# Attention steps in pairs, issued as one burst on TensorE, in a fused attention and two-layer gated network

## The chip, the cores and the metric

The kernel runs on one core of a Trainium2 chip, in one launch. The metric is the device time of that core in microseconds (us), as the median of three runs. All inputs start in the chip's memory and the result is written back there.

## What is computed

The input is q, k and v for 4 batches x 8 heads x 576 positions x 64. Two attentions are added: one over positions averaged by four (144 x 144 scores, repeated back to 576), and one over a band of 7 positions.

```python
q_d = q.reshape(B, H, Sd, 4, D).mean(axis=3)          # k_d, v_d alike; Sd = 144
out_up = np.repeat(softmax(q_d @ k_d.T / 8) @ v_d, 4, axis=2)
mask = np.abs(pos[:, None] - pos[None, :]) < 4
out_local = softmax(np.where(mask, q @ k.T / 8, -1e9)) @ v
x = (out_up + out_local)                              # to 2304 tokens x 512
h = x @ w_in;   x = (h * sigmoid(h)) @ w_out          # 512 -> 2048 -> 512
h = x @ w2_in;  out = elu(h) @ w2_out                 # the same sizes
```

The two layers are done in split precision: each float32 operand is scaled by a power of two and written as a high and a low float16 part, and three float16 products (high x high, high x low, low x high) are summed.

## The kernel before

**Tiles.** The 2304 tokens are cut into eight tiles of 288 for layer one and six of 384 for layer two. A tile of layer one has 32 places. In each of the places 0 to 15, TensorE does one hidden block (`pe_hidden`, 12 float16 matmuls of 288 columns, L760). In each of the places 16 to 31 it does a quarter of one output block (`pe_out1`, 12 such matmuls, L811; output block d has the places 16 + 4d to 19 + 4d). After hidden block f, ScalarE does its tanh (L770) and the high part of block f - 1 (`act_high`, L777), and VectorE the gate (`dve_gate1`, L787) and the low part of f - 1 (`dve_low`, L797). The hidden blocks alternate between two PSUM banks, so `pe_hidden` of f waits until the gate of f - 2 is done.

**Attention.** It is done in steps: a unit of two head pairs and half a sequence is two pooled steps (72 rows, scores of 72 x 144) and three local steps (96 rows, scores of 96 x 102 for two blocks of queries). Ten steps (two units) make the tokens of one tile. The first ten are done alone, in the opening. The ten of tile t + 1 are done in the places of tile t, for t = 0 to 6; tile 7 has none. A step is: scores on TensorE (`pe_scores`, L249 pooled, L256 local, float32, 64 x 64 or 64 x 96 parts of the array), row maxima on VectorE (`dve_stats`, L333 and L335, or L339 and L344), exponentials on ScalarE (`act_exp`, L355 or four of L361), reciprocal sums on VectorE (`dve_recip`, L374 and L376), normalising on GpSimd (`pool_norm`, L383), transposes on TensorE (`pe_turn`, L273 or L276), their copy to SBUF by ScalarE (`act_turned`, L394), values on TensorE (`pe_values`, L294 or L302), and taking the result on VectorE (`dve_values`, L405 or L420). In odd tiles VectorE also pools k (L317, with q in L313), and GpSimd pools v (`pool_v`, L430, L431, L435) from rows that SyncE loads (L916), one pair at a time through one buffer.

**Slots.** A slot k holds the scores of step k, the normalising of k - 1, the transposes and the exponentials, and the values of step k - 3. There are 13 slots. In tiles 1 to 6 a slot has two places: values and scores in the first, transposes, copy and exponentials in the second, from place 1 on. In tile 0 all of slot k stands in place 16 + k. The scores and the values of every step have a PSUM bank of their own kind and overwrite the step before, so each waits for the reader of the step before it.

**Weights.** Each weight has one scale. For it, the largest magnitudes of its 8 chunks are found (`act_weight_sum`, L588, on ScalarE, or `dve_weight_max`, L561, on VectorE), combined (`dve_weight_top`, L567), spread over the partitions by a TensorE product (L607), and turned into a scale (`dve_weight_scale`). Then each chunk gets its high part on ScalarE (`act_weight_hi`, L595) and its low part on VectorE (`dve_weight_lo`, L600). The first weight's scale is made in the opening; its chunks 4 to 7 and the whole of the second weight are handled in tile 0, at the places that lists name:

```python
HI0_AT, LO0_AT = [None] * 4 + [0, 2, 4, 6], [None] * 2 + [0, 2, 4, 6, 8, 10]
SEEN1_AT, TOP1_AT, SPREAD1_AT = [None, 1, 3, 5, 7, 8, 10, 9], 11, 13
HI1_AT, LO1_AT = [14, 15, 17, 19, 21, 23, 25, 27], [15, 16, 18, 20, 22, 24, 26, 28]
```

Output block d of tile 0 needs the low parts of chunk 2d at its first quarter and of chunk 2d + 1 at its third.

**Tokens.** After its last step, VectorE takes the maximum over the next tile's tokens (L700), TensorE spreads it (L607, after place 28), and VectorE and ScalarE scale and split the tokens (L708 to L737).

## Time and profile before

| | us |
|---|---|
| median of 3 runs | 917.59 (916.58 to 918.79) |
| the profiled execution | 918.51 |
| its span | 916.7 |
| TensorE matmuls busy | 886.7 (97%) |
| VectorE, ScalarE, GpSimd busy | 499.3, 473.3, 104.4 |
| granted TensorE clock, mean | 0.996 |

The span runs from the first instruction to the last of the profiled execution. L numbers are lines of the kernel. An engine's busy time overlaps with that of the others. The chain that ended last lies on TensorE for 86% of the span.

### The profile page before, as it was taken

The page shows a single profiled execution, that of the slowest core. Times are in us where ns is not written, and L with a number is a line of the kernel's source. Part 1 is how long each engine was busy: PE and PEld are TensorE (multiplying, and loading weights), DVE is VectorE, ACT ScalarE, POOL GpSimd, SP SyncE. Part 2 cuts the span into 40 slices and gives each one's busy share as a digit, 9 for nine tenths or more (in the row PEclk, how much of TensorE's full clock was granted, in tenths as well). Part 3 has the DMA queues.
Part 4 walks back from the last instruction along what each step waited for, and adds up shares of the span by engine and source line. Part 5 has one row for each costly group of instructions (what it writes and reads, how often), then busy time and mean ns, then how long its engine had stood idle before and what let it go on. Part 6 is the DMA issues. An engine that isn't in the chain of part 4 may idle for free.

```text
span 916.7 us, 17649 instructions
## 1 busy us (share of the span) xinstructions
PE 886.7 (97%) x6615; PEld 585.9 (64%) x6615; DVE 499.3 (54%) x1203; ACT 473.3 (52%) x1303; POOL 104.4 (11%) x139
## 2 busy tenths in 40 slices
PE   6798899999999999999999999999999999999998
PEld 4565677777777777777777865455465564554553
DVE  5886667375484675763744657146165173371540
ACT  4886647567565474562743556144164272361540
POOL 5202323012041012320110000000000000000000
PEclk9999999999999999999999999999999999999999
DMA  9902231613412223110000400000000000000000
GB/s 250 303 26 72 81 132 46 203 45 96 136 40 74 61 67 112 31 38 14 2 2 1 184 1 1 24 12 1 24 11 11 23 0 11 23 0 23 13 1 34
DMA packets 26534, 51.09 MB, mean 56 GB/s; under 512 B 1952, under 2 KB 9312, under 8 KB 26464
## 3 DMA queue, kind: packets, MB, share of 16 engines
q1 hardware_dynamic: 26464, 50.16, 17.3%
q8 instruction: 44, 0.72, 0.3%
q14 instruction: 26, 0.21, 0.1%
HBM read 45.43 MB, written 4.72 MB: 55 GB/s over the span
## 4 chain that ended last, share of the span: by engine, by line
PE 86%; ACT 4%; DVE 3%; issue 3%; DMA 2%; SPq 1%; POOL 0%; ACTq 0%; DVEq 0%
PE psum L760 37%; PE psum L861 20%; PE psum L811 20%; PE psum L302 2%; PE psum L256 2%; DMA region<-in_w_in 2%; PE psum L276 2%; PE psum L249 1%; PE psum L294 1%; ACT prob L355 1%; ACT prob L361 1%; ACT g_words L777 1%; ACT region L595 1%; DVE region L600 1%; PE psum L273 1%
## 5 line engine op out<-in xcount | busy, mean ns | idle before, releaser
L760 PE MATMUL psum<-xs_words,region 128*128 128x288 f16 (+1 forms) x2688 | 392.6, 303 | 2.0 <-DVE gs L787 1.6
L760 PEld LDWEIGHTS psum<-xs_words,region 128*128 128x128 f16 x2688 | 257.9, 98 | 121.2 <-issue 7.7
L811 PE MATMUL psum<-g_words,region 128*128 128x288 f16 x1536 | 206.0, 289 | 3.5 <-DVE region L600 3.5
L861 PE MATMUL psum<-region,g_words 128*128 128x512 f16 x864 | 188.3, 379 | 0.0
L811 PEld LDWEIGHTS psum<-g_words,region 128*128 128x128 f16 x1536 | 147.2, 99 | 43.8 <-issue 4.0
L861 PEld LDWEIGHTS psum<-region,g_words 128*128 128x128 f16 x864 | 84.5, 98 | 100.2
L842 DVE TENSOR_SCALAR region<-region 128x384 f32<-128x384 f32 x96 | 34.6, 360 | 136.5 <-ACT region L833 136.5
L383 POOL TENSOR_TENSOR prob<-prob,stat 96x408 f32<-96x408 f32 (+1 forms) x80 | 64.7, 809 | 360.2 <-DVE stat L376 360.2
L833 ACT ACTIVATE region<-psum,x_scl 128x384 f32<-128x384 f32 x96 | 55.9, 582 | 61.9 <-PE psum L760 61.9
L361 ACT ACTIVATE prob<-g_words,stat 96x102 f32<-96x102 f32 x192 | 70.5, 372 | 4.2 <-DVE stat L344 4.1
L797 DVE SCALAR_TENSOR_TENSOR g_words<-gs,g_words 128x288 f16<-128x288 f32 x128 | 70.5, 551 | 0.0
L394 ACT ACTIVATE prob_t<-psum 102x384 f32<-102x384 f32 (+1 forms) x80 | 36.2, 453 | 65.0 <-PE psum L276 42.4
L870 ACT ACTIVATE region<-psum,x_scl 128x512 f32<-128x512 f32 x18 | 12.3, 683 | 111.0 <-PE psum L861 111.0
L848 DVE SCALAR_TENSOR_TENSOR region<-region,x_scl 128x384 f32<-128x384 f32 x96 | 59.4, 619 | 11.6 <-ACT g_words L777 0.5
L770 ACT ACTIVATE act<-psum,x_scl 128x288 f32<-128x288 f32 x64 | 32.1, 502 | 62.9 <-PE psum L760 62.9
L737 ACT ACTIVATE xs_words<-x_all,x_scl 128x288 f16<-128x288 f32 (+5 forms) x30 | 22.5, 801 | 67.5 <-DVE x_scl L716 67.4
L777 ACT ACTIVATE g_words<-gs 128x288 f16<-128x288 f32 x128 | 56.1, 438 | 1.3 <-DVE gs L787 1.3
L797 DVE SCALAR_TENSOR_TENSOR g_words<-region,g_words 128x384 f16<-128x384 f32 x96 | 53.0, 552 | 0.0
L777 ACT ACTIVATE g_words<-region 128x384 f16<-128x384 f32 x96 | 50.4, 525 | 2.2 <-DVE region L848 2.2
L787 DVE SCALAR_TENSOR_TENSOR gs<-xs_words,psum 128x288 f32<-128x288 f32 x64 | 29.0, 453 | 38.6 <-ACT xs_words L770 38.4
L787 DVE SCALAR_TENSOR_TENSOR gs<-act,psum 128x288 f32<-128x288 f32 x64 | 28.9, 451 | 32.3 <-ACT act L770 32.0
L834 ACT ACTIVATE region<-psum 128x384 f32<-128x384 f32 x96 | 46.5, 484 | 0.0
(81 smaller groups left out, 748.7 us busy)
## 6 DMA issues: line engine op xcount, KB each, us to landing
x_all<-in_w_out SPq DMA_DIRECT2D x16, 512.0 KB, 7.7
x_all<-in_w_in SPq DMA_DIRECT2D x16, 512.0 KB, 4.1
region<-in_w_out SPq DMA_DIRECT2D x10, 512.0 KB, 7.5
region<-in_v_win SPq DMA_DIRECT2D x16, 306.0 KB
region<-in_k_t SPq DMA_DIRECT2D x8, 582.0 KB, 5.2
region<-in_q_t SPq DMA_DIRECT2D x16, 288.0 KB, 3.5
out<-region SPq DMA_DIRECT2D x18, 256.0 KB, 2.0
region<-in_w_in SPq DMA_DIRECT2D x8, 512.0 KB, 18.0
```

Of the source, the lines that this page charges most:

```text
L361: last = act.activation(prob[0:QB, s % 2, KW * n:KW * n + KW], s_sb[0:QB, s % 2, n, :], ACT.Exp, bias=stat[0:QB, s % 2, 0, n:n + 1], accum ...
L383: pool.tensor_tensor(own, own, stat[0:rows, s % 2, 3, 0:n].unsqueeze(2).broadcast_to([rows, n, w]), ALU.mult).then_inc(normed, 1)
L394: act.activation(prob_t[0:rows, s % 2, 0:w], psum[0:rows, pt_bank, 0:w], ACT.Copy).then_inc(turned_sb, 1)
L760: mm = pe.matmul(dst, w[:, a, f // FG, c, P * (f % FG):P * (f % FG) + P], xs[:, b, c, :], start=(c == 0 and (a, b) == (0, 0)), stop=(c == ...
L777: act.activation(g[:, 0, f, :], gs[:, f % 2, :], ACT.Copy, scale=HSHIFT / 2 if layer == 0 else 1.0).then_inc(g_hi, 1)
L787: dve.scalar_tensor_tensor(out=gs1[:, f % 2, :], in0=act1[f % 2], scalar=1.0, in1=psum[:, h_bank1[f % 2], 0:TILE1], op0=ALU.add, op1=ALU.m ...
L797: dve.scalar_tensor_tensor(out=g[:, 1, f, :], in0=gs[:, f % 2, :], scalar=HSHIFT / 2 if layer == 0 else 1.0, in1=g[:, 0, f, :], op0=ALU.mu ...
L811: mm = pe.matmul(dst, w_out1_parts[:, a, d, f, :], g1[:, b, f, :], start=(f == 0 and (a, b) == (0, 0)), stop=(f == FC - 1 and (a, b) == PA ...
L833: act.activation(act2[:, f % 2, :], src, ACT.Exp, scale=x_col(HINV)).then_inc(acted, 1)
L834: act.activation(rel2[:, f % 2, :], src, ACT.Relu, scale=HSHIFT).then_inc(acted, 1)
L848: dve.scalar_tensor_tensor(out=gs2[:, f % 2, :], in0=own, scalar=x_col(GSCL), in1=rel2[:, f % 2, :], op0=ALU.mult, op1=ALU.add).then_inc(h ...
L861: mm = pe.matmul(dst, g2[:, b, f, P * o:P * o + P], w_out2_parts[:, a, f, :], start=(f == 0 and (a, b) == (0, 0)), stop=(f == FC - 1 and ( ...
```

## The change

The scores of two steps, s and s + 1, go to the two halves of the same banks and are issued together; so are the values of two steps. What reads them waits for the second of the two (`mate`). `act_exp` of a pooled step also waits until VectorE has read the scores of its mate, since both lie in one bank. The opening keeps its single steps. The slots are replaced by a plan that names the place of each operation. In tiles 1 to 6: scores of pair p at place 2 + 4p, both exponentials one and two places later, reciprocals one more, transposes and copies at the places 7, 8, 11, 12, 15, 16, 19, 20, 23, 24, values of pair p at place 10 + 4p, taken one place later. The pooling of q and k moves from ahead of place 0 to place 0, and from place 6 to place 4. On GpSimd the two v poolings of a unit stand together ahead of the normalising of the steps 0 and 2. Tile 0 starts its attention at place 12 instead of 16.

The second weight has two scales, one for the chunks 0 to 3 (output blocks 0 and 1) and one for 4 to 7. In the opening one weight maximum moves from ScalarE to VectorE, the rest move by slots, 4 small matmuls are added before the spread, and ScalarE splits the tokens before the second weight's first sum instead of after it. The spread of the tokens' maximum in tile 0 moves from place 28 to 29, and that maximum is made in parts.

```diff
+        def mate(s, first):
+            return s if first else s | 1
+        def column0(s, first):
+            return 0 if first else BANK // 2 * (s % 2)
...
-            back = 2 if first else 1
-            if not (first and s < back):
-                done, di = (u, i - back) if i >= back else (u - 1, STEPS + i - back)
...
+            if first and s >= 2:
+                wait_scores_read(pe, base, s - 2)
+            if not first and s % 2 == 0:
+                wait_scores_read(pe, base, s - 2)
+                wait_scores_read(pe, base, s - 1)
...
-            if not (first and s == 0):
+            if (first and s > 0) or (not first and s % 2 == 0):
                 pe.wait_ge(o_used, STEPS * u + i)
...
-            dve.wait_ge(scored, step + 1)
+            dve.wait_ge(scored, step + 1 + mate(s, first) - s)
...
+            if i < DSTEPS and mate(s, first) > s:
+                v, _, e = unit_of(base, s + 1)
+                if e < DSTEPS:
+                    act.wait_ge(raw_max, DSTEPS * v + e + 1)
+                else:
+                    act.wait_ge(masked, LSTEPS * v + e - DSTEPS + 1)
...
-            dve.wait_ge(valued, step + 1)
+            dve.wait_ge(valued, step + 1 + mate(s, first) - s)
...
-        WARM_START, WARM_SLOT, WARM_SPLIT = 9, 0, 10
+        WARM_START, WARM_SLOT, WARM_TURN, WARM_SPLIT = 9, 0, 4, 10
...
+        Plan = namedtuple("Plan", "scores turn values stats recip take pool exp evict")
+        def by_pair(places, after=(0, 0)):
+            return [places[k // 2] + after[k % 2] for k in range(SEG)]
+        def planned(bursts, turned, pool, exp):
+            scores, following, values = (by_pair(bursts[n:]) for n in range(3))
+            turn = by_pair(bursts[1:], turned)
+            return Plan(scores, turn, values, scores, [e + 1 for e in exp], by_pair(bursts[2:], (1, 1)), pool, exp, turn)
+        STEADY_BURSTS = [2, 6, 10, 14, 18, 22, 26]
+        STEADY = planned(STEADY_BURSTS, (1, 2), [0, 4], by_pair(STEADY_BURSTS, (1, 2)))
+        OPENING = Plan(scores=by_pair([12, 15, 18, 21, 24]), turn=[15, 16, 18, 19, 21, 22, 23, 24, 26, 27],
+                       values=by_pair([17, 21, 22, 25, 27]), stats=by_pair([12, 15, 18, 21, 24]),
+                       recip=[14, 15, 17, 18, 20, 21, 23, 24, 26, 27], take=by_pair([18, 21, 23, 25, 28]), pool=[9, 13],
+                       exp=[13, 14, 16, 17, 19, 20, 22, 22, 25, 26], evict=[15, 16, 18, 20, 21, 22, 23, 25, 26, 27])
...
+        def pe_attention(pe, t, hf, place):
+            base, plan = 2 * t + 2, plan_of(t)
+            for s in steps_at(plan.turn, place):
+                pe_turn(pe, base, s, False)
+            for s in steps_at(plan.values, place):
+                pe_values(pe, base, s, False, hf)
+            for s in steps_at(plan.scores, place):
+                pe_scores(pe, base, s, False, hf)
+        def dve_attention(dve, t, hf, place):
+            base, plan = 2 * t + 2, plan_of(t)
+            for r in steps_at(plan.pool, place):
+                dve_pool(dve, base, r, False, hf)
+            for s in steps_at(plan.recip, place):
+                dve_recip(dve, base, s, False)
+            for s in steps_at(plan.stats, place):
+                dve_stats(dve, base, s, False, hf)
+            for s in steps_at(plan.take, place):
+                dve_values(dve, base, s, False)
+        def act_attention(act, t, place):
+            base, plan = 2 * t + 2, plan_of(t)
+            for s in steps_at(plan.evict, place):
+                act_turned(act, base, s, False)
+            for s in steps_at(plan.exp, place):
+                act_exp(act, base, s, False)
...
+        MAX_BY_DVE = [(0, 0), (0, 2), (0, 4), (0, 6), (0, 7), (1, 4), (1, 5)]
...
+        SCALED = [(0, 0, WCH), (1, 0, HALF_CH), (1, HALF_CH, WCH), (2, 0, WCH), (3, 0, WCH)]
...
-        HI0_AT, LO0_AT = [None] * 4 + [0, 2, 4, 6], [None] * 2 + [0, 2, 4, 6, 8, 10]
-        SEEN1_AT, TOP1_AT, SPREAD1_AT = [None, 1, 3, 5, 7, 8, 10, 9], 11, 13
-        HI1_AT, LO1_AT = [14, 15, 17, 19, 21, 23, 25, 27], [15, 16, 18, 20, 22, 24, 26, 28]
+        HI0_AT, LO0_AT = [None] * 4 + [1, 2, 5, 9], [None] * 2 + [1, 2, 5, 7, 8, 10]
+        SEEN1_AT = [None, 0, 2, 3, 16, 17, 15, 19]
+        TOP1_AT, SPREAD1_AT, SCALE1_AT = [6, 20], [7, 20], [7, 20]
+        HI1_AT, LO1_AT = [11, 12, 15, 18, 20, 21, 23, 25], [14, 16, 18, 20, 22, 23, 26, 27]
...
-        MAX_SLOT = {0: 6, 2: 7, 4: 8, 6: 9}
-        SUM_SLOT = {1: 6, 3: 7, 5: 8, 7: 9}
+        MAX_SLOT = {0: 6, 2: 7, 4: 9, 6: 9, 7: 10}
+        SUM_SLOT = {1: 6, 3: 7, 5: 9}
...
                 if t == 0:
+                    places(0, OPENING.take[-1] - FC)
+                    dve_part_max(dve, 1, 0)
+                    places(OPENING.take[-1] - FC, FC)
+                    for part in range(1, len(TOKEN_PARTS)):
+                        dve_part_max(dve, 1, part)
+                    dve_parts_max(dve, 1)
...
+                for s in range(SEG):
+                    if s % 2 == 0 and s < PAIRS and t % 2 == 1:
+                        for j in range(2):
+                            pool_v(pool, base, s // 2, j, False)
+                    pool_norm(pool, base, s, False)
```

## Rows read from the trace of the kernel before

**Rows 1.** Busy time by stage, TensorE: stretch, length, busy (instructions), granted clock, DMA share, GB/s.
```profile
43.02:121.51 78.49, 67.94 (x574) 0.96 0.27 88
121.51:491.32 369.81, 366.95 (x3427) 1.00 0.20 62
183.06:244.44 61.38, 61.21 (x574) 1.00 0.33 102
368.20:429.94 61.74, 61.12 (x573) 1.00 0.11 31
491.32:538.58 47.26, 47.26 (x388) 1.00 0.23 90
```

**Rows 2.** Chain of waits in order of time, tile 1: start, length, what.
```profile
149.08 0.40 PE psum L249 x4
...
151.06 0.33 PE psum L276 x4
151.39 1.47 PE psum L760 x12
152.87 0.48 PE psum L302 x8
153.35 0.53 PE psum L256 x8
153.87 1.58 PE psum L811 x12
155.45 0.25 PE psum L273 x4
...
157.17 0.40 PE psum L294 x8
```

**Rows 3.** TensorE in order of time, opening and tile 1: start, length, line, tiles, shapes, count.
```profile
6.46 1.24 PE L249 MATMUL psum<-g_words,q_pool 64*72 64x144 f32 x8
...
17.86 0.76 PE L249 MATMUL psum<-g_words,q_pool 64*72 64x144 f32 x4
...
133.76 0.41 PE L273 MATMUL psum<-ident,prob 72*72 72x72 f32 x4
```

**Rows 4.** ScalarE in order of time, tile 1, place 6, with idle time before.
```profile
133.97 0.50 ACT L770 ACTIVATE act<-psum,x_scl 128x288 f32<-128x288 f32 x1 [1.51 <-PE psum L760]
...
134.70 0.39 ACT L394 ACTIVATE prob_t<-psum 72x288 f32<-72x288 f32 x1
134.99 0.37 ACT L361 ACTIVATE prob<-g_words,stat 96x102 f32<-96x102 f32 x1
...
136.45 0.49 ACT L770 ACTIVATE xs_words<-psum,x_scl 128x288 f32<-128x288 f32 x1
```

**Rows 5.** VectorE in order of time, tile 3, around the pooling at place 6.
```profile
259.04 1.34 DVE L317 TENSOR_REDUCE g_words<-region 128x288 f32<-128x1152 f32 x1
260.30 0.44 DVE L787 SCALAR_TENSOR_TENSOR gs<-xs_words,psum 128x288 f32<-128x288 f32 x1
...
261.38 0.57 DVE L339 SCALAR_TENSOR_TENSOR g_words<-psum,region 96x408 f32<-96x408 f32 x1
...
262.48 0.15 DVE L374 TENSOR_SCALAR stat<-stat 96x4 f32<-96x4 f32 x1
```

**Rows 6.** ScalarE in order of time, tile 0: the tanh of the blocks 3 and 5.
```profile
50.53 0.49 ACT L770 ACTIVATE xs_words<-psum,x_scl 128x288 f32<-128x288 f32 x1
...
54.05 0.50 ACT L770 ACTIVATE xs_words<-psum,x_scl 128x288 f32<-128x288 f32 x1
```

**Rows 7.** VectorE in order of time, tile 0: a low part of the second weight.
```profile
72.63 1.28 DVE L600 SCALAR_TENSOR_TENSOR region<-x_all,w_scl,region 128x1024 f16<-128x1024 f32 x1
```

**Rows 8.** TensorE in order of time, tile 0.
```profile
74.05 2.37 PE L811 MATMUL psum<-g_words,region 128*128 128x288 f16 x11 [3.15 <-DVE region L600]
...
114.94 0.49 PE L607 MATMUL psum<-ident,x_scl 128*128 128x128 f32 x2 [2.92 <-DVE x_scl L700]
115.27 6.25 PE L811 MATMUL psum<-g_words,region 128*128 128x288 f16 x36
```

280 lines of the change are left out of this document (142 added, 138 removed).

## The prediction, made before the changed kernel ran

> **What bounds the kernel now.** I read busy time by stage first [rows 1]: in the tiles 1 to 6 TensorE is busy for 366.95 of 369.81 us. Then the chain of waits [rows 2]: it steps there from TensorE group to TensorE group. So what counts is TensorE's own time, and its stalls. By stage: tile 7, which has no attention, takes 47.26 us; tile 2 takes 61.38, tile 5 (odd, with the pooling of k) 61.74; tile 0, from its first block at 43.02 to 121.51, takes 78.49. Ten attention steps thus cost a quiet tile 61.38 - 47.26 = 14.12 us of TensorE. Tile 0 has on top of that 78.49 - 47.26 - 14.12 = 17.1 us of waiting and slow clock.
>
> **Part 1, pairs in the tiles 1 to 6, on TensorE.** [Rows 2] give what a step costs between blocks: values of a local step 0.48, scores of a local step 0.53, scores of a pooled step 0.40, values of a pooled step 0.40, a transpose 0.33 local and 0.25 pooled. A block of 12 takes 1.47 after a transpose but 1.58 after scores or values, so each burst costs another 0.11 at its end.
>
> What a second step of the same kind adds inside a burst is seen only in the opening [rows 3]: two pooled scores back to back take 1.24, one alone 0.76, so the second adds 0.48, at about half the speed (one alone is 0.47 busy in the tiles). At full speed that is 0.24 for 2 x 144 columns. By columns: pooled values 4 x 72 = 288 columns, 0.24; local values 4 x 96, 0.32; local scores 4 x 102, 0.34. I take these. The bounds are 0.24 for every kind, and the full price of rows 2 (0.40 to 0.53), in case nothing is shared.
>
> The new bursts:
> - place 2, pooled + pooled scores: 0.40 + 0.24 + 0.11 = 0.75
> - place 6, local + local scores: 0.53 + 0.34 + 0.11 = 0.98
> - place 10, values 0, 1, scores 4, 5: 0.40 + 0.24 + 0.53 + 0.24 + 0.11 = 1.52
> - place 14, values 2, 3, scores 6, 7: 0.48 + 0.32 + 0.40 + 0.34 + 0.11 = 1.65
> - place 18, values 4, 5, scores 8, 9: 0.48 + 0.24 + 0.53 + 0.34 + 0.11 = 1.70
> - place 22, values 6, 7: 0.40 + 0.32 + 0.11 = 0.83
> - place 26, values 8, 9: 0.48 + 0.32 + 0.11 = 0.91
>
> Sum 8.34. The ten transposes stay single: 4 x 0.25 + 6 x 0.33 = 2.98. Together 11.3 instead of 14.12: 2.8 us less a tile.
>
> A block after a burst pays 0.11, one after a transpose nothing [rows 2]. The Trainium skill (TensorEngine Tiling (Array Packing), Key Properties) says that changing the tiling mode, and not just the tile, drains TensorE; by it the toll is paid once for each kind in a burst, which is the sum above. The other reading, a toll at every step, is rival 3.
>
> **Part 2, what the other engines add in the tiles.** Here I follow the queues. Times are counted from the end of block 7, the block after the burst at place 6. ScalarE starts the tanh of a block 0.21 after its end (tanh at 133.97 [rows 4], the transposes behind the block at 133.76 [rows 3]). From rows 4: tanh and high part take 0.73, the copy 0.29 (local about 0.39), the four exponentials 1.46, after which the next tanh starts. So tanh 7 at 0.21, copy 0.94, exponentials of step 2 from 1.23 to 2.69, tanh 8 at 2.69. Its gate begins 0.53 later and takes 0.44 [rows 5], to 3.7. TensorE wants that gate for block 10, at 0.25 + 1.47 + 0.25 + 1.47 = 3.44. Before, a burst of about 1 us lay in between and covered this; now it does not: a stall of 0.25. At place 11, with local copies and transposes, 0.2. At place 3 the exponentials are pooled (two, not four) and nothing is late; from place 15 on no tanh follows. Even tiles: 0.45.
>
> VectorE has two row maxima at a burst place: 1.10 each for local steps (261.38 to 262.48) [rows 5]. At place 6 they end 3.8 after block 6's end, then gate 7 to 4.25, and block 9 wants it at 4.42: just covered. In odd tiles the pooling eats this cover. At place 0 it now follows gate 0 (which begins at 2.2 from the tile's start, ends 2.6), and q and k take 0.66 + 1.3 (the k part 1.3) [rows 5], to 4.6; the scores of place 2 want it at 4.45: 0.15. At place 4 it pushes gate 5 to 0.6 after TensorE wants it for block 7, and the maxima at place 6 then push gate 7 to 0.7 after block 9 wants it; the 0.25 of the even tiles hides in that. Odd tiles: 0.15 + 0.6 + 0.7 + 0.2 = 1.65.
>
> GpSimd does v poolings before the normalising of step 0 and 2. In odd tiles the first two can run in the tile before; the second two end some 3 us before the transpose of step 2 at place 11. SyncE's loads for the next tile wait for scores and values that now come earlier or within a place of before. Nothing is charged; if the rows of v come late, it is up to the 3 us of one load and pooling, in three tiles (9). After place 26, taking and the maximum over the tokens end about 0.8 before the spread after place 28.
>
> New tiles: even 47.26 + 11.3 + 0.45 = 59.0, odd 47.26 + 11.3 + 1.65 = 60.2. Six of them: 357.6, against 369.81 measured: **12.2 us less**. That the old stalls (tile 5's 0.36 over tile 2) go with it is in this difference.
>
> **Part 3, opening and tile 0.** One sum of 1.04 leaves ScalarE's path in the opening, but a maximum on VectorE and another order give part back: 0.4 less. The second weight's first sum, formerly hidden while the tokens' scale was made, now stands between the split and the first tanh: 1.05 more, since ScalarE sets the pace there [rows 6] (two places take 54.05 - 50.53 = 3.52; less two times 0.73, a sum and a high part take 1.03 each). There are 7 such chunks in the first 12 places instead of 10, so ScalarE catches up by place 7; then VectorE has a scale and three low parts of 1.2 [rows 7] close together at places 7, 8 and 10 and delays blocks 10 and 11 by 1.2 in all. Place 12 starts at 65.4, as against 64.3 before.
>
> From there: 20 places x 1.47 = 29.4; attention: 2.98 for the transposes, and bursts 0.75 (place 12), 0.98 (15), 0.88 (18, scores), 0.75 (17, values), 1.65 (21), 0.86 (22), 0.98 (24), 0.83 (25), 0.91 (27), 8.6 in all; two spreads 0.5. That is 106.9. Stalls: the transpose of step 0 at place 15 for its reciprocal on VectorE, 1.2; chunk 1's low part behind the sum of chunk 4 on VectorE, at place 18, 1.5; chunk 2's behind chunk 5's sum and two row maxima, at place 20, 1.6; values of steps 4 and 5 at place 22 for the taking of step 3, 0.9; the transpose of step 9 and its copy at place 27, 1.9 + 0.7 (exponentials, reciprocal, normalising and copy in a row); the split of the tokens 0.3. Sum 8.1, end at 115.0. The waits that this replaces are the 3.15 for the second weight, the 2.92 for the maximum, and the slow clock behind both [rows 8]. 121.5 - 115.0 = **6.5 us less**.
>
> The 36 matmuls after the idle 2.92 took 6.25 [rows 8] where three groups of 1.47 make 4.41, and tile 0's granted clock is 0.96 against 1.00 [rows 1]. If the stall at place 27 does the same, 1.7 is lost again; the bound is kept for the range. The Trainium skill (TensorE: Matmul & The Clock Gate, Part 1: The HAM clock gate) tells of the clock as two levels, the lower one after idling; if it fell at place 27 the sum would be 1.7 more.
>
> **Sum.** 12.2 + 6.5 = 18.7. Against the profiled execution's own 918.51 (span 916.7 and 1.8 around it) that is 899.8; the median of the runs is 0.9 lower than that execution, so **899** for the median.
>
> **Rivals.**
> 1. The covers hold everywhere: queues have a little more room than I count. Then no stalls in the tiles (3 x 0.45 + 3 x 1.65 = 6.3 less) and half of tile 0's 8.1 go: 899 - 10 = 889. For it: all my stalls in the tiles are under 0.75. Against: in tile 5 a pooling without a pair already cost 0.36. 0.17.
> 2. Tile 0 gains nothing: the second scale, the sums and the low parts on VectorE, and the last three steps in a row pace it as before. 899 + 6.5 = 905.5. For it: seven waits in a chain, each feeding the next. 0.17.
> 3. The toll is paid at every step, and pairing saves only the entry and the 0.11 of six bursts: some 1.1 a tile, not 2.8. 899 + 6 x 1.7 = 909. For it: nothing in a tile shows two steps in one burst. Against: rows 3. 0.08.
> 4. Slower than before: in the places 3 to 16 both exponentials of a pair stand ahead of a tanh that TensorE waits for, not one. Each pair then costs 1.46 + 0.29 more, three pairs in the hidden places, 5.3 us a tile against the 2.8 saved: 6 x (5.3 - 0.45) = 29 more, 928. It decides from 2.8 + 6.5 / 6 = 3.9 a tile. For it: two copies and eight exponentials in two places are 3.5 us, while two blocks and two transposes are 3.4. Against: they stand in two places, with a tanh between, and the burst after them gives 1.5 back. 0.04.
>
> The forecast itself: 0.54, with its own range 894 to 904.
>
> **Chances and range.** 8 in 10 needs rival 1's upper and rival 2 and 3's lower parts: 890 to 907. Two runs of this kernel that differ by less than 0.2% (1.8 us) can't be told apart. Faster 0.95, same 0.01, slower 0.04.
>
> **What would show it.** Stage lengths: even tiles 59.0, odd 60.2, tile 0 ending near 115. In TensorE's order: groups L249 x8, L256 x16 and, at place 10, L294 x16; a group of two local scores should start its successor 0.34 later than one. Waits of L760 on the gate (L787) of about 0.25 at block 10 in even tiles, and 0.6 and 0.7 at blocks 7 and 9 in odd tiles. In tile 0, no wait of 3 us before place 16, waits on L600 at the places 18 and 20, on L383 at 27. Wrong would be: bursts in which the second step costs as much as the first; tiles of over 61 us with L760 waiting for L787 in every pair; or a transpose in an odd tile that waits for GpSimd's v pooling.

## The result, and the profile after

The changed kernel takes **910.83 us** (median of 4 runs, 909.59 to 911.54) where the kernel before, run beside it, takes 917.78 (4 runs). The ratio is 0.9932, with a 95% interval of [0.9921, 0.9944]: 6.9 us faster. The forecast was 899.0 with a range of 890 to 907, so the sign was right, the size was nearly three times too large, and the time lies outside the range, near the figures of rivals 2 and 3.

The profiled execution took 909.59 (span 907.8), the fastest of the four; the median is 1.2 above it. Busy time by stage of the changed kernel, all engines: stretch, length, busy time and instructions of TensorE, its weight loads, VectorE, ScalarE and GpSimd, granted clock, DMA share, GB/s. The stretches are tile 0, tiles 1 to 6, and tile 7:

```profile
41.65:117.62 75.97, 63.59 (x574) 47.43 (x575) 54.95 (x132) 52.65 (x139) 12.80 (x13) 0.98 0.29 95
117.62:179.62 62.00, 59.56 (x572) 46.69 (x570) 38.83 (x101) 39.86 (x128) 14.48 (x19) 1.00 0.31 90
179.62:239.08 59.46, 59.45 (x575) 47.04 (x572) 34.34 (x102) 39.52 (x128) 10.37 (x14) 1.00 0.37 117
239.08:301.53 62.45, 60.04 (x574) 46.97 (x572) 43.36 (x107) 35.78 (x116) 14.06 (x19) 1.00 0.23 65
301.53:361.61 60.08, 59.40 (x572) 46.72 (x570) 38.81 (x101) 35.36 (x116) 13.04 (x16) 1.00 0.23 74
361.61:423.08 61.47, 59.30 (x572) 46.79 (x570) 37.97 (x99) 31.55 (x112) 12.35 (x16) 1.00 0.09 26
423.08:482.23 59.15, 59.14 (x572) 46.73 (x570) 33.69 (x97) 31.21 (x112) 7.84 (x10) 1.00 0.01 2
482.23:529.49 47.26, 47.26 (x388) 37.81 (x386) 27.95 (x51) 25.38 (x46) 0.00 (x0) 1.00 0.24 90
```

Beside [rows 1]: tile 2 went from 61.38 to 59.46 and tile 6 to 59.15, where 59.0 was forecast. But the odd tiles 1, 3 and 5 take 62.00, 62.45 and 61.47, longer than a tile before (tile 5 was 61.74), where 60.2 was forecast. TensorE's busy time fell everywhere to 59.1 to 60.0; in the odd tiles 2.2 to 2.4 us of idle time now stand beside it. Tiles 1 to 6 sum to 364.61 (before 369.81, forecast 357.6), and tile 0 ends at 117.62 (before 121.51, forecast 115.0; counted to the first matmul of tile 1, as here, the kernel before has 121.35). Tile 7 has not changed in length.

So the 9.8 us between the forecast for a profiled execution (899.8) and 909.59 are: odd tiles 5.3 (185.92 against 180.6), even tiles 1.7 (178.69 against 177.0), tile 0 and the opening 2.6, other 0.2.

The price of the bursts was right. The chain of waits of the changed kernel in tile 2, in order of time: start, length, what:

```profile
207.04 0.81 PE psum L319 x16
207.85 0.40 PE psum L265 x4
208.25 0.35 PE psum L272 x8
208.60 1.58 PE psum L850 x12
...
215.18 0.48 PE psum L319 x8
215.66 0.25 PE psum L311 x8
215.91 0.88 PE psum L272 x16
```

Two local values take 0.81 (forecast 0.48 + 0.32), pooled values behind local ones 0.25 (0.24), two local scores 0.88 (0.53 + 0.34), a local score behind a pooled one 0.35 (0.34), and the block behind a burst 1.58 again, as in [rows 2].

What stands in the odd tiles is a pair of waits that TensorE did not have before. TensorE in order of time in tile 3 (239 to 269 us) of the changed kernel: those of its block groups that waited for another engine, and the transposes ahead of two of them:

```profile
248.06 3.11 PE L850 MATMUL psum<-xs_words,region 128*128 128x288 f16 x24 [0.27 <-DVE gs L877]
...
255.19 0.41 PE L289 MATMUL psum<-ident,prob 72*72 72x72 f32 x4
256.52 3.11 PE L850 MATMUL psum<-xs_words,region 128*128 128x288 f16 x24 [0.92 <-DVE gs L877]
...
264.43 0.49 PE L292 MATMUL psum<-ident,prob 96*102 96x96 f32 x4
265.88 3.15 PE L850 MATMUL psum<-xs_words,region 128*128 128x288 f16 x24 [0.95 <-DVE gs L877]
```

They begin with the blocks 5, 9 and 13, each waiting for a gate (L877) on VectorE; the pair are the blocks 9 and 13. Block 9 starts 1.33 after the transpose ahead of it, where 0.25 is the undisturbed distance, and block 13 starts 1.45 after its transpose instead of 0.33. So the stalls of tile 3 are 0.23 (scores at place 2), 0.44 (block 5), 1.08 (block 9) and 1.12 (block 13). The expectations below were written with 1.02 and 1.08 for the last two. Forecast were 0.15 at place 2, 0.6 at block 7, 0.7 at block 9, and at block 13 nothing. Block 7 has no stall in tile 3; in the tiles 1 and 5 it has 0.29, and block 5 none.

What precedes block 13 is seen on VectorE and GpSimd together, changed kernel, tile 3, in order of time (L877 gate, L887 low part, L397 and L399 reciprocal; L453, L454, L458 v pooling, L406 normalising):

```profile
259.13 0.73 POOL L453 TENSOR_TENSOR region<-region 72x256 f32<-72x256 f32 x1 [3.15 <-DMA region<-in_v_rows]
259.49 0.46 DVE L877 SCALAR_TENSOR_TENSOR gs<-xs_words,psum 128x288 f32<-128x288 f32 x1 [1.36 <-ACT xs_words L860]
259.82 0.73 POOL L454 TENSOR_TENSOR region<-region 72x256 f32<-72x256 f32 x1
259.86 1.00 DVE L887 SCALAR_TENSOR_TENSOR g_words<-gs,g_words 128x288 f16<-128x288 f32 x1
260.62 0.82 POOL L458 TENSOR_TENSOR region<-region 72x256 f32<-72x256 f32 x1
260.79 1.51 DVE L397 TENSOR_SCALAR stat<-stat 96x4 f32<-96x4 f32 x1
261.41 0.86 POOL L406 TENSOR_TENSOR prob<-prob,stat 96x408 f32<-96x408 f32 x1
...
262.58 0.86 POOL L406 TENSOR_TENSOR prob<-prob,stat 96x408 f32<-96x408 f32 x1 [0.31 <-DVE stat L399]
262.81 0.95 DVE L887 SCALAR_TENSOR_TENSOR g_words<-gs,g_words 128x288 f16<-128x288 f32 x1
```

The low part of a hidden block takes 0.45 elsewhere (265.74 in the same tile) and 1.00 and 0.95 here, while GpSimd works; a reciprocal sum of four columns, 0.15 in [rows 5], takes 1.51: it ends at 262.30, 0.03 after GpSimd's chain of four. The gate, which reads one operand from PSUM, keeps its 0.46.

### The profile page after: what moved, and what is told of

Read it like the earlier page. It is cut to its first block, busy times and chain, and to the rows that moved or that the text cites. A ratio compares the mean times of both kernels' runs of the same rounds, so it can differ in the third digit from the quotient of the medians.

```text
span 907.8 us, 17669 instructions
## 1 busy us (share of the span) xinstructions
PE 873.0 (96%) x6621; PEld 585.7 (65%) x6621; DVE 504.5 (56%) x1215; ACT 469.0 (52%) x1299; POOL 104.2 (11%) x139
## 4 chain that ended last, share of the span: by engine, by line
PE 84%; DVE 8%; ACT 4%; issue 2%; POOL 1%; DMA 0%; SPq 0%; DVEq 0%; ACTq 0%; POOLq 0%
PE psum L850 36%; PE psum L953 21%; PE psum L901 19%; PE psum L319 2%; PE psum L272 2%; PE psum L292 2%; DVE g_words L887 1%; PE psum L265 1%; ACT prob L384 1%; DVE region L676 1%; PE psum L311 1%; POOL prob L406 1%; DVE g_words L334 1%; DVE gs L877 1%; DVE stat L397 1%
## 5 line engine op out<-in xcount | busy, mean ns | idle before, releaser
L850 PE MATMUL psum<-xs_words,region 128*128 128x288 f16 (+1 forms) x2688 | 388.7, 303 | 10.7 <-DVE gs L877 9.7
L901 PE MATMUL psum<-g_words,region 128*128 128x288 f16 x1536 | 202.4, 287 | 1.4 <-DVE region L676 1.4
L406 POOL TENSOR_TENSOR prob<-prob,stat 96x408 f32<-96x408 f32 (+1 forms) x80 | 65.6, 820 | 327.5 <-DVE stat L399 327.5
L887 DVE SCALAR_TENSOR_TENSOR g_words<-gs,g_words 128x288 f16<-128x288 f32 x128 | 67.6, 528 | 1.2 <-ACT g_words L867 1.2
L940 DVE SCALAR_TENSOR_TENSOR region<-region,x_scl 128x384 f32<-128x384 f32 x96 | 59.4, 618 | 11.3 <-DVE region L934 0.2
L860 ACT ACTIVATE xs_words<-psum,x_scl 128x288 f32<-128x288 f32 x64 | 31.9, 499 | 57.6 <-PE psum L850 57.4
L887 DVE SCALAR_TENSOR_TENSOR g_words<-region,g_words 128x384 f16<-128x384 f32 x96 | 53.0, 552 | 0.0
L877 DVE SCALAR_TENSOR_TENSOR gs<-act,psum 128x288 f32<-128x288 f32 x64 | 29.1, 454 | 38.9 <-ACT act L860 38.3
```

The source lines that it names most:

```text
L406: pool.tensor_tensor(own, own, stat[0:rows, s % 2, 3, 0:n].unsqueeze(2).broadcast_to([rows, n, w]), ALU.mult).then_inc(normed, 1)
L850: mm = pe.matmul(dst, w[:, a, f // FG, c, P * (f % FG):P * (f % FG) + P], xs[:, b, c, :], start=(c == 0 and (a, b) == (0, 0)), stop=(c == ...
L860: act.activation(act1[f % 2], psum[:, h_bank1[f % 2], 0:TILE1], ACT.Tanh, scale=x_col(HINV)).then_inc(acted, 1)
L877: dve.scalar_tensor_tensor(out=gs1[:, f % 2, :], in0=act1[f % 2], scalar=1.0, in1=psum[:, h_bank1[f % 2], 0:TILE1], op0=ALU.add, op1=ALU.m ...
L887: dve.scalar_tensor_tensor(out=g[:, 1, f, :], in0=gs[:, f % 2, :], scalar=HSHIFT / 2 if layer == 0 else 1.0, in1=g[:, 0, f, :], op0=ALU.mu ...
L901: mm = pe.matmul(dst, w_out1_parts[:, a, d, f, :], g1[:, b, f, :], start=(f == 0 and (a, b) == (0, 0)), stop=(f == FC - 1 and (a, b) == PA ...
```

## The experiments

All times are medians. The ratio is to the kernel before run at the same time, whose medians are 916.97 to 917.88. The lengths of the tiles are those of one execution each, the profiled one, which is not always typical: in all_three it took 905.44, the others 907.64 to 909.82, and in best it was the slowest. Where there is one run there is no interval.

| kernel | median us (runs) | ratio to before | tile 0 | tiles 1 to 6 |
|---|---|---|---|---|
| changed kernel | 910.83 (4) | 0.9932 [0.9921, 0.9944] | 75.97 | 62.00 59.46 62.45 60.08 61.47 59.15 |
| pairs_only | 910.56 (4) | 0.9913 [0.9891, 0.9936] | 78.04 | 61.37 59.45 62.21 59.61 61.51 59.14 |
| tile0_only | 916.9 (10) | 0.9988 [0.9976, 0.9999] | 78.43 | 62.03 61.37 62.02 61.67 61.71 61.37 |
| v_small | 907.68 (1) | | 76.81 | 60.86 59.46 61.32 59.61 60.40 59.15 |
| k_small | 907.31 (1) | | 76.83 | 60.69 59.45 61.18 59.61 60.35 59.14 |
| norm_first | 908.59 (4) | 0.9901 [0.9881, 0.9921] | 76.85 | 61.80 59.45 62.07 59.60 61.49 59.14 |
| pools_moved | 905.86 (1) | | 75.98 | 60.76 59.45 61.26 59.60 60.37 59.14 |
| v_first | 907.21 (1) | | 75.97 | 61.23 59.46 61.63 59.61 60.53 59.15 |
| all_three | 908.58 (4) | 0.9912 [0.9895, 0.9928] | 75.21 | 61.56 59.46 61.01 60.04 59.82 59.15 |
| pools_v | 906.96 (6) | 0.9899 [0.9879, 0.9919] | 76.99 | 60.66 59.45 60.92 59.61 59.81 59.14 |
| pairs_best | 908.70 (6) | 0.9913 [0.9898, 0.9928] | 78.28 | 61.24 59.45 60.72 59.61 59.82 59.14 |
| scores_15 | 907.29 (1) | | 78.04 | 60.63 59.45 61.28 59.61 59.82 59.14 |
| warm | 906.29 (4) | 0.9878 [0.9864, 0.9892] | 73.73 | 64.15 59.45 60.80 59.61 59.83 59.15 |
| after_warm | 908.55 (6) | 0.9906 [0.9890, 0.9923] | 75.57 | 62.24 59.46 62.38 60.12 61.54 59.14 |
| best | **902.95** (5) | 0.9848 [0.9828, 0.9867] | 75.34 | 61.17 59.45 60.98 59.98 59.81 59.15 |

### Which part of the change gives what

pairs_only: the kernel before, with the pairs and the plan in tiles 1 to 6; opening, one scale and tile 0 as before. tile0_only: the changed kernel with single steps in tiles 1 to 6.

```diff
-                    for k, half in slots_in(hf is not None, f, t):
-                        slot_pe(pe, 2 * t + 2, k, SEG, half, hf=hf)
+                    if hf is not None and t > 0:                  # pairs_only
+                        pe_attention(pe, t, hf, f)
...
+        SINGLE_TILES = range(1, 7)                                # tile0_only
...
+                if half == 0 and k < SEG:
+                    pe_scores(pe, base, k, 2, hf)
```

> The kernel before with the pairs in the tiles 1 to 6 alone; tile 0, the opening and the weights as before. By the two traces the six tiles went from 369.81 to 364.7 us, so 5.1 of the gain are theirs. If tiles and tile 0 are independent (theory A), this kernel is 5 us faster than before and its tiles are the even 59.2 to 60.1 and the odd 61.5 to 62.5 of the changed kernel. If the pairs also shift what tile 0 leaves to tile 1 (theory B: v rows and second weight late), tile 1 alone differs by over 0.5.

> The changed kernel with single steps in the tiles 1 to 6, at the places they had before; opening, tile 0, weights and two scales as changed. Theory A (parts independent): the gain left is that of opening and tile 0, 121.5 - 117.6 = 3.9 us, so 913 to 914, and the tiles take 369 to 370. Theory B: more than 1 us beside that.

The pairs alone are 7.3 us by the medians, 8.0 [5.9 to 10.0] by the ratio, which is all of the gain; opening, two scales and the new tile 0 are 1.1 us [0.1 to 2.2] by the ratio. Forecast were 12.2 and 6.5. Both terms were too large, and not by the same cause, as the next runs show. The expectation for tile0_only, 3.9, was missed too: its tile 0 ends at 120.18, only 1.2 before the 121.35 of the kernel before, after a fall of TensorE's clock that is larger than in the changed kernel (see below). Of the two theories on pairs_only, B holds in a small part: tile 1 takes 61.37 beside the changed kernel's 62.00, and tile 4 59.61 beside 60.08.

### The odd tiles: who delays VectorE

v_small: the v poolings outside the opening work on 16 of 256 columns (8 of 128, twice). k_small: the pooling of k outside the opening makes 8 of 144 groups. Each leaves out the rest of those sums.

```diff
-            rows = [raw[0:SPH, :, f, :] for f in range(FACTOR)]
+            rows = [raw[0:SPH, :, f, 0:8] ... ]              # v_small
-                    k_pool[:, par], k_sb[:, par, :, HALO:HALO + S] ...
+                    k_pool[:, par, :, 0:8], k_sb[:, par, :, HALO:HALO + FACTOR * 8] ...   # k_small
```

> The changed kernel, but GpSimd's v pooling outside the opening sums 8 columns of each row instead of 128; the rest of v's average is left out. Waits and order stay. Theory P (VectorE's operations that read and write SBUF alone and GpSimd's hold each other up): in odd tiles the low part of 0.95 to 1.00 us and the reciprocal's first operation of 1.5 us in front of block 12 go back to 0.45 and 0.15, the 1.08 stall at block 13 falls under 0.3, and the 1.02 at block 9 hardly moves; odd tiles 1 us shorter. Theory Q (VectorE's queue is late from the k pooling all the way): both stalls stay, odd tiles within 0.3 of 61.5.

> The changed kernel, but VectorE's k pooling outside the opening sums 8 of 144 groups, so 0.1 instead of 1.3 us; the rest of k's average is left out. Theory Q: the stalls at the scores of place 2 (0.15), at block 7 or 5 (0.35) and at block 9 (1.02) go, and that at block 13 (1.08) too, odd tiles 59.2 to 59.5. Theory P: the first three go, the one at block 13 stays, odd tiles 60.2 to 60.5.

TensorE in tile 3 from 252 us on, the block groups that waited. v_small:

```profile
257.29 3.11 PE L850 MATMUL psum<-xs_words,region 128*128 128x288 f16 x24 [0.92 <-DVE gs L877]
```

and k_small:

```profile
265.21 3.15 PE L852 MATMUL psum<-xs_words,region 128*128 128x288 f16 x24 [0.95 <-DVE gs L879]
```

VectorE in v_small, the same low part and the same reciprocal sum as at 259.86 and 260.79 above:

```profile
260.63 0.45 DVE L887 SCALAR_TENSOR_TENSOR g_words<-gs,g_words 128x288 f16<-128x288 f32 x1
261.00 0.16 DVE L397 TENSOR_SCALAR stat<-stat 96x4 f32<-96x4 f32 x1
```

Of the two waits each run takes away just one. Without GpSimd's v poolings block 13 no longer waits and block 9 still does; without the long k pooling it is the other way round. Each is worth 1.1 to 1.3 in tiles 1, 3 and 5. With the poolings short, the low part goes from 1.00 to 0.45 and the reciprocal sum from 1.51 to 0.16. So block 13's wait comes from GpSimd's v poolings, which lengthen VectorE's own operations, and not from values that came late. Without the k pooling the tiles 1 and 3 stay at 60.69 and 61.18, longer than the 60.2 to 60.5 expected.

### Repairing the odd tiles and the waits of tile 0

```diff
-        STEADY = planned(STEADY_BURSTS, (1, 2), [0, 4],
+        STEADY = planned(STEADY_BURSTS, (1, 2), [-1, 8],          # pools_moved: q, k ahead of gate 0, at place 8
+                if t % 2 == 1:                                     # v_first: GpSimd, ahead of the normalising
+                    for k in range(PAIRS):
+                        pool_v(pool, base, k // 2, k % 2, False)
+                if t == 0 and place in (14, 26, 27):               # norm_first: VectorE, ahead of a low part
+                    dve.wait_ge(normed, SEG + {14: 1, 26: 9, 27: 10}[place])
```

all_three has the three together; pools_v the first two; pairs_best the first two on pairs_only.

> The changed kernel; in tile 0, VectorE waits at the places 14, 26 and 27 for GpSimd's normalising before it starts the low part of a chunk, instead of running it at the same time. Theory P (a low part and a normalising hold each other up; the three normalisings of 1.6 to 1.8 us go back to 0.66 and 0.86): TensorE's waits at the places 15, 26 and 27 (1.96, 1.40, 2.86) each shrink by 0.9 to 1.0, the clock stays at full, tile 0 is 2.5 to 4.5 us shorter, 906 to 908.5. Rival R (the long normalisings are only drawn long and the chain of exponentials and reciprocals sets the transposes): waits unchanged within 0.2, and the low parts 0.7 later cost up to 1 us: 910.5 to 912.

> The changed kernel; in the tiles 1 to 6 the pooling of q and k stands ahead of place 0, as before, and at place 8 instead of place 4. Theory Q for the first three stalls of odd tiles: those at the scores of place 2 (0.15), at block 5 to 7 (0.35) and at block 9 (1.02) go, since VectorE is free in front of gates 5 and 7; odd tiles 1.2 to 1.5 shorter. Theory P says that the stall at block 13 stays at 1.08. Rival: the pooling pushes gate 9 instead and a stall of 0.5 to 1.3 comes up at block 11. Even tiles within 0.1 of 59.15 to 59.6.

> The changed kernel; GpSimd does all four v poolings of an odd tile ahead of the normalising of step 0, instead of two there and two ahead of step 2. Theory P: their collision with the low parts and the reciprocal in front of block 12 is gone, the stall at block 13 falls from 1.08 to under 0.3, and odd tiles are 0.8 to 1.0 shorter, unless the rows of v land late and the transpose of step 0 waits for GpSimd (up to 2 us more at block 8). Theory Q: the stall at block 13 stays.

> The three edits together: low parts after the normalising in tile 0, pooling at -1 and 8, v poolings first. If P and Q hold and the parts add: odd tiles 59.4 to 59.9, tile 0 as in the run with the low parts after the normalising, together 903 to 906. If the pooling only moves the stall, 906 to 909.

> The changed kernel with q and k pooled at the places -1 and 8 of every tile instead of 0 and 4, and in odd tiles all four v poolings ahead of the normalising. By the one-look runs of each alone: pooling moved takes 1.1 off an odd tile and v first 0.8; together the odd tiles come to 59.7 to 60.4 and the even ones stay at 59.15 to 59.45. Against the changed kernel that is 4.5 to 6 us off: 905 to 906.5. If all_three's median of 908.58 came from its waits in tile 0 rather than from the clock, this one is below it by 1 us or more; if the clock falls at random, the two medians agree within 1 us.

> The kernel before with pairs in tiles 1 to 6, the poolings moved and v first as in pools_v, but opening and tile 0 as before. pairs_only measured 910.56; the odd tiles lose another 1 to 1.9 each, so 905 to 907.5. If opening, first tile and two scales are worth 1 us, as tile0_only says, it is 1 us above pools_v; if they are worth nothing on this base, the two agree within 0.5.

Moving the poolings of q and k takes 1.1 to 1.2 off each odd tile, v first 0.8 to 0.9; together tile 5 is at 59.81, below the forecast's 60.2. The effects are not quite separate. In v_first block 13 no longer waits, but block 9 waits 0.3 longer (1.22 beside 0.92). In pools_moved block 11 waits for 0.25, as its rival has it in small, and block 13 still for 0.69. Against the changed kernel, pools_v is the first of these whose interval lies clear of the changed kernel's ([0.9879, 0.9919] and [0.9921, 0.9944]). norm_first's meets it at 0.9921, and all_three's overlaps: its 908.58 misses the 903 to 906 expected. pools_v is 1.6 us below all_three by the medians, 1.2 by the ratios, with overlapping intervals, so its two readings of all_three's median are not told apart.

In tile 0 the hold-up goes the other way. VectorE's low part of the second weight (L676) and GpSimd's normalising of step 8 (L406), changed kernel, and the transposes (L292) that wait for it:

```profile
103.02 1.25 DVE L676 SCALAR_TENSOR_TENSOR region<-x_all,w_scl,region 128x1024 f16<-128x1024 f32 x1
103.17 1.82 POOL L406 TENSOR_TENSOR prob<-prob,stat 96x408 f32<-96x408 f32 x1 [4.88 <-DVE stat L399]
...
105.05 0.54 PE L292 MATMUL psum<-ident,prob 96*102 96x96 f32 x4 [1.40 <-POOL prob L406]
...
109.91 0.54 PE L292 MATMUL psum<-ident,prob 96*102 96x96 f32 x4 [2.86 <-POOL prob L406]
```

The same in norm_first, where the low part comes behind the normalising:

```profile
104.25 0.86 POOL L406 TENSOR_TENSOR prob<-prob,stat 96x408 f32<-96x408 f32 x1 [4.89 <-DVE stat L399]
105.14 1.28 DVE L676 SCALAR_TENSOR_TENSOR region<-x_all,w_scl,region 128x1024 f16<-128x1024 f32 x1 [0.98 <-POOL prob L406]
105.16 0.54 PE L292 MATMUL psum<-ident,prob 96*102 96x96 f32 x4 [0.45 <-POOL prob L406]
...
109.08 0.54 PE L292 MATMUL psum<-ident,prob 96*102 96x96 f32 x4 [1.90 <-POOL prob L406]
```

The normalising takes 0.86 instead of 1.82, and the waits fall by 0.95 and 0.96; at place 15 from 1.96 to 0.99 in all_three. The forecast had not counted these three times 0.96. The wait at place 18, where the low part now comes later, grows from 1.22 to 1.67. The Trainium skill (SBUF — State Buffer, Who interferes with whom) says that VectorE and GpSimd share one pair of ports, that a VectorE instruction with two inputs in SBUF, as a low part has, contends with a GpSimd instruction that reads SBUF, and, of VectorE's modes that use both ports, that whoever issues first has the pair for the whole instruction while the other is fully blocked. The trace fits: 1.82 is 0.86 and 0.96 more, behind a low part that began 0.15 earlier and had 1.10 left; and a v pooling holds VectorE up, as seen above, in tile 3.

Yet norm_first's profile has tile 0 at 76.85, longer than the changed kernel's 75.97, with three shorter waits (2.9 us less) and a longer one (0.5 more). What took it back is the clock.

### The clock in tile 0

In the profile of every kernel without filling the granted clock fell once or twice between 72 and 120 us. Busy time of TensorE by stretch of 4 us (length, busy, granted clock, DMA share, GB/s); changed kernel:

```profile
72.00:76.00 4.00, 2.81 (x28) 0.82 0.49 132
76.00:80.00 4.00, 4.00 (x38) 0.75 0.03 8
```

norm_first:

```profile
80.00:84.00 4.00, 4.00 (x28) 0.57 0.45 131
...
108.00:112.00 4.00, 2.82 (x28) 0.90 0.09 10
112.00:116.00 4.00, 4.00 (x24) 0.67 0.96 338
```

A fall is a stretch at 0.50 (the lower level, 1.2 GHz) inside these windows. In the changed kernel's profile it is 4 x (0.18 + 0.25) = 1.7 us of lost clock, in norm_first 3.4, in tile0_only 4 x (0.31 + 0.50) = 3.2 in the windows 108 to 116. Each follows an idle time of TensorE of 1.67 to 3.15 us, but not each such idle time is followed by one: the 1.96 at place 15 was followed by a fall in the changed kernel's profile and by none in tile0_only's. Behind the idle times of 1.40 and 1.43 there was none in any profile. after_warm is the changed kernel with the two waits for the normalising of the steps 0 and 9 filled, warm is all_three with the same; TensorE has such matmuls in the opening already (`pe_keep_warm`).

```diff
+            if base == 2 and not first and s in (0, 9):
+                words = ident[:, :].bitcast(F16)
+                pe.wait_ge(turned_sb, STEPS * u + i)
+                for _ in range({0: 18, 9: 26}[s]):      # after_warm; warm and best: 12 and 20
+                    pe.matmul(dst[:, 0:256], words[:, 0:P], words[:, 0:256], start=True, stop=True)
             pe.wait_ge(normed, STEPS * u + i + 1)
```

> This is all_three with matmuls that compute nothing added in tile 0: 12 of 128x256 ahead of the transpose of step 0 (place 15) and 20 ahead of that of step 9 (place 27), in the time in which TensorE waits for GpSimd's normalising. Theory C (in tile 0 it is the waits themselves plus the clock that falls behind them; each fall costs 1.7 us, and in every kernel so far one or two fell between 72 and 120 us): the granted clock stays at 1.00 in tile 0, tile 1 starts at 115.4 to 115.8 (all_three's 117.06 less its one fall of 1.7) and the median is 1.7 to 3 us below all_three's 908.58, at 905.5 to 907. Rival D (what sets the end of tile 0 is the chain of VectorE, ScalarE and GpSimd, and TensorE's clock only rides on it): tile 1 starts within 0.5 of all_three's and the median stays at 908 to 909.

> The changed kernel, with nothing but matmuls that compute nothing added in tile 0: 18 of 128x256 ahead of the transpose of step 0 and 26 ahead of that of step 9, where TensorE waits for the normalising. Theory C (the forecast for tile 0 missed the clock and waits that were longer than counted): the granted clock stays 1.00 between 68 and 120 us, the waits stay in place under the filling, tile 0 is 1.5 to 3.5 shorter than the changed kernel's typical 76.8 (with one fall) to 78.4 (with two), so 74.5 to 75.5, and the median is 908 to 909.3 against 910.83. Rival D (the other engines set the end, the clock rides on it): the clock may stay up, but tile 0 stays at 76 or more and the median at 910 to 911.

> All that the runs pointed to: q and k pooled at the places -1 and 8, low parts behind the normalising at three places of tile 0, matmuls that compute nothing in two waits of tile 0, and the v poolings ahead of the normalising in tiles 3 and 5 only. In warm, where they stood ahead in tile 1 too, one buffer for the rows of v took turns of 5.2 us between load and pooling, and a wait of 3.2 us and a fall of the clock followed in tile 1 (64.15 us long). If that is the cause, tile 1 is 60.6 to 61.0, tile 0 73.7, the others as in warm, and the sum is 905.0 - 3.3 = 901.7 of span, 903.5 for the execution and 903.5 to 904.5 for the median. Rival (the gain of tile 0 is always given back in tile 1, since the loads of its rows set its pace): tile 1 stays above 62.5 and the median at 905.5 to 906.5.

after_warm, the busy time of TensorE by stretch, with tile 0 whole in the first row:

```profile
41.63:117.20 75.57, 66.78 (x619) 1.00 0.29 93
72.00:76.00 4.00, 4.00 (x45) 1.00 0.48 133
...
112.00:116.00 4.00, 4.00 (x35) 1.00 1.05 398
```

The clock stays at 1.00 in the whole of tile 0. Each against the kernel before beside it, the changed kernel is 6.9 us faster and after_warm 8.5, so the falls were worth about 1.5 us in the median (the intervals of the two ratios overlap by a hair, 0.9921 and 0.9923). The other executions say the same: the mean granted clock of the whole span is 1.00 in five of after_warm's six (0.983 in the profiled one, from its opening), and 0.996 to 0.998 in all four of the changed kernel's. The profiled tile 0 is only 0.4 shorter than the changed kernel's, because that one had its fall at 72 to 80, where the wait that follows at 79.64 (1.21 us in after_warm, none in the changed kernel) takes it up. A fall at 108 to 116 has nothing behind it to take it up: v_small, k_small and pools_v, whose tile 0 is programmed alike, had theirs there, and their tile 0 takes 76.8 to 77.0, while pools_moved and v_first had the early one and take 75.98. The changed kernel's profiled execution was its fastest, and it has a mean clock of 0.998 where the other three have 0.996. That would fit one early fall there and more of them in the others, but those three have no trace that shows where.

The other waits of tile 0 stand in after_warm as before. TensorE's groups in tile 0 that waited for another engine, after_warm:

```profile
79.64 1.63 PE L906 MATMUL psum<-g_words,region 128*128 128x288 f16 x12 [1.21 <-DVE region L681]
...
104.62 0.54 PE L297 MATMUL psum<-ident,prob 96*102 96x96 f32 x4 [1.40 <-POOL prob L411]
```

So rival theory D (the other engines set the end, the clock rides on it) is right for the early fall and wrong for the late one. after_warm's median lies in the 908 to 909.3 expected, its tile 0 just above the 74.5 to 75.5. warm's median of 906.29 is in its range too, though its tile 1 starts at 116.46 and not at 115.4 to 115.8.

In warm, tile 0 came down to 73.73, and tile 1 went up to 64.15. GpSimd in tile 1, warm, in order of time: the first operation of each v pooling (that of the first pair falls in the time of tile 0), and the normalising of the steps 0 and 1 behind them:

```profile
119.79 0.72 POOL L458 TENSOR_TENSOR region<-region 72x256 f32<-72x256 f32 x1 [8.02 <-DMA region<-in_v_rows]
...
125.06 0.72 POOL L458 TENSOR_TENSOR region<-region 72x256 f32<-72x256 f32 x1 [2.96 <-DMA region<-in_v_rows]
...
130.26 0.72 POOL L458 TENSOR_TENSOR region<-region 72x256 f32<-72x256 f32 x1 [2.90 <-DMA region<-in_v_rows]
...
132.61 1.50 POOL L411 TENSOR_TENSOR prob<-prob,stat 72x288 f32<-72x288 f32 x2
```

With v first, four pairs go one after another through one buffer, some 5.2 us each (2.9 of load and 2.3 of pooling), and the normalising stands behind them; TensorE waited 3 us for it, and the clock fell to 0.82 and 0.75 from 132 to 140. The earlier tile 1 starts, the longer this wait: none where it starts at 118.3 or 118.4 (v_first, pools_v), 1.55 at 117.06 (all_three), 2.96 at 116.46 (warm). Of the 1.41 between the last two, 0.60 is the earlier start and 0.61 a normalising that began later (132.61, against 132.00). So part of what all_three gained in tile 0 it gave back here. best is warm with v first in the tiles 3 and 5 only:

```diff
-                if t % 2 == 1:
+                if t in (3, 5):
```

Its tile 1 takes 61.17 and its runs 902.49 to 907.2; the profile is of the slowest of them, with a fall at 80 to 88 us and an opening that ended at 43.92, where the others ended at 41.4 to 42.9. The median is 902.95, 1.5% below the kernel before and, by the two ratios, 0.8% below the changed one; the expectation was 903.5 to 904.5. The rival (tile 1 takes back what tile 0 gives) put it at 905.5 to 906.5, and that is out by the median. The profile can't say it, since its tile 1 starts at 119.26, late enough for either order.

pools_v and pairs_best differ only in opening and tile 0, and ran side by side: 906.96 against 908.70, 1.7 us, with overlapping intervals. That agrees with tile0_only's 1.1. pairs_best itself missed its 905 to 907.5.

> The changed kernel with the two poolings of q and k at the places -1 and 8 and all v poolings first, and with the scores of steps 2 and 3 issued ahead of the transposes of steps 0 and 1 at place 15 of tile 0. Theory E (TensorE stands at place 15 for the normalising of step 0 while scores that it could do stand behind it): the wait of 2.0 at place 15 shrinks by the burst's 0.9 to about 1.1, the later waits stay, and tile 0 is 0.5 to 0.9 shorter than in pools_v. Rival (the chain of the other engines sets the later waits, and they take up what place 15 gives): tile 0 within 0.3 of pools_v's.

scores_15 is pools_v with the scores at place 15 of tile 0 issued ahead of the transposes.

```diff
+            ahead = t == 0 and place == 15
+            if ahead:
+                for s in steps_at(plan.scores, place):
+                    pe_scores(pe, base, s, False, hf)
```

The wait at place 15 shrank from 1.96 to 0.75, with a new one of 0.26 for the exponentials ahead of the scores, but the wait at place 18 grew from 1.22 to 1.96: 2.97 instead of 3.18 in all. With 3.4 us of clock lost at 108 to 116 (1.7 in pools_v), tile 0 took 78.04 against 76.99, so its length fits neither band, and it is one execution. By the waits, place 18 takes what place 15 gives, as the rival says: what TensorE waits for there is a low part on VectorE.

## Why the prediction was wrong, point by point

- **Bursts, 11.3 a tile, 2.8 saved.** Right, each term that the chain above shows within 0.02. Rival 3 (a toll at every step) is out, although its 909 is near the time.
- **Even tiles, 59.0.** 59.15 and 59.46 came; the 0.31 more of tile 2 is the spread of a weight's maximum (L683) behind place 2, which tile 6 has not. Tile 4 took 60.08. There GpSimd's v pooling began 0.05 before the low part of a weight at 353.81, which took 1.75 instead of 1.28, and the spread of the tokens' maximum came 0.67 late. In ten of the fourteen other kernels tile 4 takes 59.6, in three 60.0 to 60.1 (with single steps 61.67). The traces of the latter three (all_three, after_warm, best) have the pooling 0.01 to 0.15 ahead of the low part, which takes 1.65 to 1.79. In pools_v and v_first the low part is 0.09 and 0.22 ahead: it keeps its 1.27 and 1.28, and GpSimd's first operation takes 1.77 and 1.64 instead of 0.72. So a tenth of a microsecond in the landing of the rows of v decides which engine pays; no run sets it on purpose.
- **Odd tiles, 60.2: the step that failed first.** The forecast counted v pooling as work in GpSimd's queue and wrote "Nothing is charged". It has its price on VectorE: 1.12 at block 13, and by v_small 1.14, 1.13 and 1.07 in the tiles 1, 3 and 5. That is 3.3 of the 5.3 us that these tiles take too long, and the odd tiles are the larger part of the whole miss. [Rows 5] show VectorE's operations at their undisturbed lengths only, and I used them for all. The k pooling was priced right in sum: 1.2 a tile above an even one, where k_small takes off 1.31, 1.27 and 1.12. It is wrong in place: block 9 waits 1.08 instead of 0.7, and the 0.6 at block 7 is 0.29 in the tiles 1 and 5, and nothing in tile 3, where block 5 waits 0.44. Of the remaining 2.0 us, 0.46 lie ahead of the scores at place 2 in tile 1 (5.10 from its start, against 4.64 in the tiles 3 and 5), and in tile 3, measured by tile 6, 0.32 in the spread behind place 2 and 0.46 around the late spread after place 28, which the forecast left out; the rest is in pieces of 0.15 and less.
- **Tile 0, ending at 115.0.** Place 12 began at 64.45, 0.95 earlier than forecast, but the rest took 53.2 instead of 49.6. Waits of at least 0.3, taking place 18's from after_warm, are 1.96 + 1.21 + 1.43 + 0.72 + 0.32 + 1.40 + 2.86 = 9.9, where 8.1 were counted: the queue on VectorE was read nearly right at the places 18 and 20 (1.5 and 1.6 forecast), but normalising while a low part ran cost 0.96 three times, at the places 15, 26 and 27. That is 1.8 of the 3.6. Another 0.5 is the fall of the clock, 1.7, where the wait of 1.21 at place 18 would have been. Some 1.3 us more are in TensorE's own groups and short waits; they are not assigned.
- **The clock.** The forecast saw that the wait at place 27 might bring it down, priced that at 1.7, and then left it out of the sum. The size of one fall was right. It fell once or twice in the profiles of all kernels without filling, and when it fell moves the length of one and the same tile 0 by up to 1.0 us. In the median the falls are about 1.5 us, by after_warm.
- **Rival 2** (tile 0 gains nothing, 905.5) is nearest to what tile 0 did: 1.1 of 6.5. Its cause, "seven waits in a chain", is borne out in part: there are seven waits, and scores_15 shows one taking up another. But they are not a pace that can't be moved: warm's tile 0 takes 73.73.
- **The range** up to 907 had room for rival 2 alone, or for longer tiles alone. They came together: 899, and 7.0 for the tiles 1 to 6 (364.61 - 357.6), and 5.4 for opening and tile 0 (6.5 - 1.1, by tile0_only's ratio) is 911.4; 910.83 was measured.

## What to carry to other kernels

When work is packed closer, add up what VectorE and GpSimd do at the same time, not only each queue: here operations of both that read SBUF lengthened each other by 0.5 to 1.4 us, up to as long as the other went on working. Take gaps away in front of the bound engine in an order that keeps a slower path behind (one buffer, load and pooling in turn) from showing itself, and look at the next stage when a stage got shorter. A wait of 2 us on TensorE is worth filling with matmuls that compute nothing where it can't be avoided: two fillings gave about 1.5 us here, at the edge of what the intervals show.

## What the runs showed of the hardware that was not expected

- The hold-up between VectorE and GpSimd goes both ways and hits small operations hardest: a reciprocal sum of four columns, from 0.15 to 1.51; the low part of a hidden block, from 0.45 to 1.00; on GpSimd a normalising, from 0.66 to 1.63 and from 0.86 to 1.82. VectorE's operations with an operand in PSUM (L877, 0.46) kept their length.
- In the opening the recorded clock doesn't tell TensorE's speed. It reads 0.50 from 12 to 40 us in the profiles of pools_v and after_warm, and 1.00 in those of the kernel before and of pairs_best. Yet the same group takes the same time in both, and twice what it takes in the tiles (L265 and L249 x4: 0.76, in the tiles 0.41 to 0.47). First pools_v, a stretch and a group in it, then the kernel before:

```profile
16.00:20.00 4.00, 3.92 (x30) 0.50 1.07 238
17.57 0.76 PE L265 MATMUL psum<-g_words,q_pool 64*72 64x144 f32 x4
...
16.00:20.00 4.00, 3.70 (x28) 1.00 1.05 239
17.86 0.76 PE L249 MATMUL psum<-g_words,q_pool 64*72 64x144 f32 x4
```

  So that the opening of pools_v ended at 41.41, the earliest of all, says nothing of what a slow clock costs: by the lengths of the groups, it is slow in the opening of both, as the prediction had read it. In tile 0 record and lengths agree: a group of 12 matmuls at 74.44 in the changed kernel, with the clock recorded at 0.82 and then 0.75, takes 2.94 instead of 1.64.
- Why the same wait brings the clock down in one execution and not in the next is open: behind the unfilled wait of 1.67 at place 18 it fell in best's profile (0.81 and 0.77 from 80 to 88) and not in warm's.
